# One issue instead of two for the first q and k loads, and the last k stacking ahead of a weight chunk in SyncE's queue

### Which function is being tuned?

```python
q_bits = (einsum('bhsd,dk->bhsk', q, proj) > 0)            # 6 bits; k_bits the same
mask = q_bucket[:, :, :, None] == k_bucket[:, :, None, :]
scores = where(mask, scale * q @ k.T, -1e9)
attn = softmax(scores)
x = (attn @ v).transpose(0, 2, 1, 3).reshape(B * S, H * D)  # 1536 x 512
...
e_idx = argmax(x @ w_gate + modality_bias[modality_id], axis=1)
out[mask] = gate_w[mask, None] * (maximum(x[mask] @ w1[e], 0) @ w2[e])
...
h = x @ w_in
y = (maximum(h, 0) + alpha * minimum(h, 0)) @ w_out
```

### Which lines change?

The two loads of each half or whole head become one, with a source that is read twice (a broadcast); the waits for 32 become waits for 16. In SyncE's loop, for j = 6, the stacking of k for pair 7 now stands ahead of the load of weight chunk 1, which stood ahead of it.

```diff
+        def head_twice(x, hd, cols):
+            return x[0, hd * HD:hd * HD + HD, cols].unsqueeze(0).broadcast_to([2, HD, cols.stop - cols.start])
...
-            for rows in (TOP, BOT):
-                sp.dma_start(k_twice[rows, 0, 0:HALF], k[0, TOP, 0:HALF]).then_inc(k_first[0], 16)
-            for rows in (TOP, BOT):
-                sp.dma_start(q_twice[rows, 0, 0:HALF], q[0, TOP, 0:HALF]).then_inc(q_first[0], 16)
+            sp.dma_start(k_twice[:, 0, 0:HALF], head_twice(k, 0, slice(0, HALF))).then_inc(k_first[0], 16)
+            sp.dma_start(q_twice[:, 0, 0:HALF], head_twice(q, 0, slice(0, HALF))).then_inc(q_first[0], 16)
             sp.dma_start(cst[:, 0:N_EARLY], consts[:, 0:N_EARLY]).then_inc(cst_in, 16)
-            for rows in (TOP, BOT):
-                sp.dma_start(k_twice[rows, 1], k[0, BOT]).then_inc(k_second, 16)
-            for rows in (TOP, BOT):
-                sp.dma_start(q_twice[rows, 1], q[0, BOT]).then_inc(q_second, 16)
+            sp.dma_start(k_twice[:, 1], head_twice(k, 1, slice(0, SEQ))).then_inc(k_second, 16)
+            sp.dma_start(q_twice[:, 1], head_twice(q, 1, slice(0, SEQ))).then_inc(q_second, 16)
...
             for j in range(1, PAIRS):
+                if j + 1 < PAIRS:
+                    stack_k(j + 1)
                 if j == 6:
                     load_chunk(1)
-                if j + 1 < PAIRS:
-                    stack_k(j + 1)
                 if 2 * j + 2 < BH:
                     load_v(2 * j + 2)
...
-            for rows in (TOP, BOT):
-                act.dma_start(k_twice[rows, 0, HALF:SEQ], k[0, TOP, HALF:SEQ]).then_inc(k_first[1], 16)
-            for rows in (TOP, BOT):
-                act.dma_start(q_twice[rows, 0, HALF:SEQ], q[0, TOP, HALF:SEQ]).then_inc(q_first[1], 16)
+            act.dma_start(k_twice[:, 0, HALF:SEQ], head_twice(k, 0, slice(HALF, SEQ))).then_inc(k_first[1], 16)
+            act.dma_start(q_twice[:, 0, HALF:SEQ], head_twice(q, 0, slice(HALF, SEQ))).then_inc(q_first[1], 16)
```

More of the change, by code:

```diff
@@ L1413, in _ @@
                 cols = slice(hf * HALF, hf * HALF + HALF)
-                act.wait_ge(k_first[hf], 32)
+                act.wait_ge(k_first[hf], 16)
                 act.activation(ak[:, 0, 0, cols], k_twice[:, 0, cols], ACT.Copy).then_inc(first_k_hi, 1)
@@ L1417, in _ @@
                 cols = slice(hf * HALF, hf * HALF + HALF)
-                act.wait_ge(q_first[hf], 32)
+                act.wait_ge(q_first[hf], 16)
                 act.activation(bq[:, 0, 0, cols], q_twice[:, 0, cols], ACT.Copy, scale=-SCALE).then_inc(first_q_hi, 1)
                 act.activation(aq[TOP, 0, 0, cols], q_twice[TOP, 0, cols], ACT.Copy, scale=-SCALE).then_inc(a_q_top, 1)
-            act.wait_ge(k_second, 32)
+            act.wait_ge(k_second, 16)
             act.activation(ak[:, 0, 1], k_twice[:, 1], ACT.Copy).then_inc(first_k_hi, 1)
-            act.wait_ge(q_second, 32)
+            act.wait_ge(q_second, 16)
             act.activation(bq[:, 0, 1], q_twice[:, 1], ACT.Copy, scale=-SCALE).then_inc(first_q_hi, 1)
```

### Where does the old version spend its time?

One profiled execution on the slowest core, in us unless ns is written; L12 is line 12 of the kernel. 1 busy time (PEld: TensorE's weight loads), 2 busy tenths in 40 slices (PEclk: granted clock), 3 DMA queues, 4 the chain that ended last, 5 costly groups with the idle time before them and its releaser, 6 DMA issues.

```text
span 690.3 us, 12108 instructions
## 1 busy us (share of the span) xinstructions
PE 681.0 (99%) x3972; PEld 606.1 (88%) x3974; DVE 456.6 (66%) x969; ACT 348.6 (51%) x697; POOL 259.9 (38%) x350
## 2 busy tenths in 40 slices
PE   7999999999999999999999999999999999999998
PEld 3899999999999989989988998888888888888886
DVE  6798888889899889514411217666676666666664
ACT  5688888888887893224411115333343333433332
POOL 5579877877887971312015100600016000000000
PEclk9899999999999999999999999999999999999999
DMA  8476676857446510891013008200003000010001
GB/s 251 98 215 150 222 210 172 248 147 226 122 106 160 177 61 25 273 346 46 37 61 106 15 32 274 61 0 0 0 22 100 0 0 1 0 62 0 0 0 61
DMA packets 44081, 70.53 MB, mean 102 GB/s; under 512 B 4365, under 2 KB 21517, under 8 KB 44037
## 3 DMA queue, kind: packets, MB, share of 16 engines
q1 hardware_dynamic: 38996, 57.40, 28.4%
q0 software_dynamic: 2560, 8.39, 3.8%
q10 hardware_dynamic: 2480, 4.20, 1.7%
HBM read 34.60 MB, written 17.30 MB: 75 GB/s over the span
## 4 chain that ended last, share of the span: by engine, by line
PE 94%; DVE 3%; ACT 1%; DMA 1%; issue 1%; SPq 0%; DVEq 0%; ACTq 0%
PE bank L1030 9%; PE bank L1260 6%; PE bank L1261 6%; PE bank L1262 6%; PE bank L1272 6%; PE bank L1273 6%; PE bank L1274 6%; PE bank L1013 5%; PE bank L1049 5%; PE bank L1014 4%; PE bank L1051 4%; PE bank L1201 3%; PE bank L1205 3%; PE bank L1203 3%; PE bank L1165 3%; PE bank L1164 3%
## 5 line engine op out<-in xcount | busy, mean ns | idle before, releaser
L1372 ACT ACTIVATE probs<-bank,raffine 128x768 f32<-128x768 f32 x96 | 95.3, 993 | 31.7 <-DVE raffine L1660 31.5
L1652 DVE TENSOR_REDUCE bank<-bank 128x1 f32<-128x768 f32 x96 | 92.4, 963 | 10.7 <-PE bank L1014 9.1
L1030 PE MATMUL bank<-cst,probs 128*128 128x128 f32 x576 | 81.6, 276 | 1.3 <-DVE pt_lo L1668 1.1
L1521 ACT ACTIVATE wi_hi<-ff_raw 128x512 fp32r (+1 forms) x48 | 30.4, 633 | 91.5 <-PE bank L1262 89.2
L1030 PEld LDWEIGHTS bank<-cst,probs 128*128 128x128 f32 x576 | 68.3, 141 | 8.4 <-issue 2.2
L1954 DVE SCALAR_TENSOR_TENSOR ht_lo<-bank,ht_hi 128x512 fp32r<-128x512 f32 x28 | 19.0, 689 | 85.2 <-ACT ht_hi L1463 85.2
L1668 DVE TENSOR_TENSOR pt_lo<-bank,pt_hi 128x384 fp32r<-128x384 f32 x128 | 70.2, 549 | 7.2 <-ACT pt_hi L1389 6.2
L1260 PE MATMUL bank<-x_hi,wi_hi 128*128 128x512 f32 (+1 forms) x192 | 74.4, 387 | 0.0
L1261 PE MATMUL bank<-x_lo,wi_hi 128*128 128x512 f32 (+1 forms) x192 | 73.9, 385 | 0.0
L1262 PE MATMUL bank<-x_hi,wi_lo 128*128 128x512 f32 (+1 forms) x192 | 73.9, 385 | 0.0
L1049 PE MATMUL bank<-pt_hi,v_split 128*128 128x384 f32 x192 | 72.8, 379 | 0.0
(11 more groups left out here) (316 smaller groups left out, 1649.5 us busy)
## 6 DMA issues: line engine op xcount, KB each, us to landing
stacks<-nat SPq DMA_DIRECT2D x84, 192.0 KB, 4.0
y_slots<-zeros SPq DMA_DIRECT2D x14, 512.0 KB, 3.9
w_raw<-in_moe_w SPq DMA_DIRECT2D x6, 1024.0 KB, 10.7
ff_raw<-in_moe_w_in SPq DMA_DIRECT2D x8, 512.0 KB, 6.3
ff_raw<-in_moe_w_out SPq DMA_DIRECT2D x4, 1024.0 KB, 10.0
y_slots<-y_sb ACTq DMA_DIRECT2D x14, 256.0 KB
v_raw<-in_v SPq DMA_DIRECT2D x16, 192.0 KB, 4.1
x_rows<-x_out SPq DMA_DIRECT2D x8, 384.0 KB, 3.4
```

Of the source, the lines that this page charges most:

```text
L1030: mm = pe.transpose(lane[1 + hf][:, t * P:t * P + P], probs[:, m % 3, kt * P:kt * P + P], C["ident"])
L1372: act.activation(probs[:, m % 3, :].rearrange("p (a c) -> p a c", a=2), s_ps[m % 2], ACT.Exp, bias=raffine[:, col, 1:2], scale=raffine[:, ...
L1652: dve.tensor_reduce(rmin_ps[n % 2], s_ps[n % 2], AX.XY, ALU.min).then_inc(rmin_done, 1)
```

### How fast was the old version?

| | |
|---|---|
| median of 3 runs | 693.67 us (692.4 to 696.16) |
| the profiled execution | 692.4 us, span 690.3 us |
| busy: PE, PEld, DVE, ACT, POOL | 681.0, 606.1, 456.6, 348.6, 259.9 us |
| share of PE in the span | 99% |
| chain that ended last | PE 94%, DVE 3%, ACT 1%, DMA 1%, issue 1% |
| six issues of `stack_k(7)` (L471 to L473) | 206.38 to 210.50 us |
| end of the split of k that they wait for (POOL L691) | 206.35 us |
| chunk loads 0 and 1 (L537) | both between 197.12 and 202.24 us |
| first scores matmul of step 84, the first of pair 7 | 224.10 us |
| wait of TensorE for all others, 172 to 262 us | 1.1 us |

### What was expected?

TensorE, busy 99% of the span, was taken to bound the kernel. The sum 693.7 - 0.6 (start) + 8 (stalls) + 2 (clock) = 703.1 us gave a forecast of 703.0 us, range 698.5 to 707.5.

### Did it help?

The kernel now needs 4.9% more time.

The kernel after takes 728.34 us (median; 725.89 to 729.35), the kernel before 693.28 us in the runs beside it: ratio 1.0493, 95% interval 1.045 to 1.0535, so 35 us more. The forecast was 703.0 us: the direction held, the size didn't.

What follows compares the result with a forecast made beforehand.

Steps and rivals of the forecast that it cites:

- the prediction's first term: At the start, merged half-loads mean fewer issues ahead of the first q tile, bringing it 0.6 us forward.
- 8 us of stalls: TensorE's waits after the k stacking goes ahead of weight chunk 1, about 8 us in all.
- GpSimd was to stand still 7.8 us: At the split of weight chunk 1, GpSimd waits 7.8 us; TensorE stalls 4.1 us at the values matmul.
- Two more microseconds for the clock: After a TensorE stall, the granted clock may be lower, counted as 2 us.
- A second stall of 3.9 us: At pair 7's first scores, k features behind chunk 3 land near 232 us, bringing the stall to about 8 us.

### Why the direction was right and the size wrong

**The main cause of the 35 us is the merged loads, at 27 us.** With them alone the kernel took 720.66 us, 1.0391 times before (1.0372 to 1.0409). Their source has a dimension of 2 outermost, and such loads move 47 to 49 GB/s with 0.13 to 0.14 of the DMA engines' time used, where the loads before moved 329 GB/s at a share of 1.03 from 8 to 16 us. For an engine at work both give 20 to 21 GB/s: too few engines had work, and they weren't slower. ScalarE's last copy for the first pair starts at 38.4 instead of 10.95 us, 27.5 us later; the whole attention phase hangs on it, and TensorE, 99% busy before, has nowhere to catch up.

That it is the outermost dimension, and not the double reading, was shown by three changes to the merged loads, one run each, for their timing only (they put other values or another order of rows into pair 0). With each row read twice but 64 outermost, the run took 694.2 us and that copy started at 9.0 us. With 2 outermost but no stride of zero, 720.6 us and 39.1 us. With 4 outermost the rate doubled to 97 to 102 GB/s, and the run took 708.2 us. The runs of the kernel before beside them lay between 692.8 and 694.8 us, so steps of 14 and 27 us are no noise. The Trainium skill, page "DMA: Bandwidth & Descriptors", section "Rules for kernel authors", says that an outermost dimension smaller than 16 confines a DMA to at most that many engines, and names the leading broadcast as a case. By that rule the trace agrees: 2 of 16 is 0.125, and 0.14 was measured.

**The step that failed** was the prediction's first term: merged loads are fewer issues, so the first q tile comes 0.6 us forward. The term was priced as issue time alone; the shape of the transfer was not asked about. In place of -0.6 us it was worth +27 us. The issue times did not even fall: two issues of SyncE lasted 7.88 and 9.38 us. Where 64 stood outermost, fewer issues did bring the first q copy forward, from 6.99 to 5.42 us, and even then the kernel took no less time. The direction came out right for the smaller part of the loss only: slower was forecast for the sake of the swap, and most of the loss came from what was counted as a gain. In that the hit was luck.

**That the swap costs time was right**: alone it took 700.11 us, 1.0107 times before (1.0073 to 1.0141), 7.4 us, where 10 us were forecast (8 us of stalls and 2 us of clock). Point by point:

- GpSimd was to stand still 7.8 us for weight chunk 1 and TensorE 4.1 us behind it. Measured with the swap alone: 8.54 and 4.71 us. The chunk landed 4.0 us after its issue (211.14 to 215.17 us), not 3.5; it now follows six stackings in the queue, which may be why, but no run shows it. Moving the chunk's split behind the probabilities of two tiles in GpSimd's order removed this wait.
- Two more microseconds for the clock: measured with the swap alone, a granted clock of 0.66 between 220 and 225 us and 1.00 after, so at most (1 - 0.66) x 5 = 1.7 us. The work from that values matmul to the next step's transposes took 3.46 us (221.84 to 225.30 us) instead of 2.02 us (216.62 to 218.64 us), so 1.4 us. Nearly right in size. Not every stall cost clock: after TensorE's wait of 2.51 us in the kernel with the later split the granted clock stayed at 1.00 (225 to 230 us).
- A second stall of 3.9 us at the first scores of pair 7 did not come in the traced run of that kernel, one of two near 698 us; two others took 702 us and have no trace, so whether it came there is open. The prediction had the next v load wait for the v split that GpSimd was late with; in the trace after, the v load goes out at 241.52 us and that split runs only from 248.30 us, so the load waits for an earlier one. SyncE's queue was therefore less late than forecast: chunk 2 was issued 6.6 us after chunk 1 (240.43 to 247.03 us) and not 12.5. The slower TensorE also needed the features later. That the danger is real shows where the first stall was removed: then TensorE waited 2.51 us for the k features of pair 7, and the kernel took 696.61 us, 3.9 us over the kernel before instead of 7.4.

The two parts add up: 27.0 + 7.4 = 34.4 us, and both together cost 35.1 us. The range of 698.5 to 707.5 us holds the time of the swap alone; the merge, counted as a small gain, was 27 of the 35 us.

### What carries over to other kernels?

Two DMAs of 64 partitions are not the same as one with a source of [2, 64, n]: before merging, see which dimension stands outermost, and read the share of the DMA engines next to the GB/s in the traces; here a share of 0.13 to 0.14, while loads were waiting, was work for about two of 16 engines. For a head that has to stand in both halves of the partitions, the two DMAs of the kernel before were the fast form of those run here that puts the rows in their places. A reordering in a queue must be followed into every engine that takes its work in a fixed order: here a load whose wait was already over was put behind stackings that still had to wait, and the engine that needed the load had it in front of work that TensorE needed. Saved issue time is small (here 0.4 to 0.7 us for each issue); a term of that size doesn't deserve more attention than the question whether the transfer itself stays the same.

### What did the runs show of the hardware that was not expected?

An issue on SyncE is not always short: behind slow loads one lasted 7.88 us and the next, an ordinary v load, 9.38 us, so loads that had nothing to do with the merged ones were late as well (23.9 us from issue to landing for that v load; 5.7 us was the median of the two v loads of the same stretch before). What holds the issue up, no run shows.

An earlier start need not shorten the kernel. With 64 outermost the last q copy started 1.9 us earlier than before, yet the one run took 694.2 us beside 693.7 (692.8 to 694.8). TensorE's granted clock was 0.52 of full between 16 and 24 us there, 0.71 before, after idle time that ended at 16.46 us in the one (1.85 us) and at 17.48 us in the other (1.84 us). One run doesn't settle whether the clock is what took the gain.
